# Moving operands of TensorE read in alternating 16-column pieces, and moved by 128 bytes

## What was changed

`by_lines` gives an operand of 512 columns another order: columns 0 to 15, then 256 to 271, then 16 to 31, then 272 to 287, and so on. It is applied to the moving operand and to the output of all matmuls of the steps alike, so that each column of the result lands where it did; the operands of the last tile (192 columns) stay as they are. `lines_between` grows from 16 to 48 floats, which moves the tensors declared behind it (`relu_hi` to `gate_lo`) by 128 bytes; the weights stay where they were.

```diff
-        lines_between = sb("lines_between", [128, 16])
+        lines_between = sb("lines_between", [128, 48])
...
+            def by_lines(ap):
+
+                if ap.shape[1] < TILE:
+                    return ap
+                return ap.rearrange("p (j o e) -> p o j e", j=2, e=16)
+
             def with_hi(out_ap, w_hi, w_lo, v_hi, start):
 
+                out_ap, v_hi = by_lines(out_ap), by_lines(v_hi)
                 pe.matmul(out_ap, w_hi, v_hi, start=start, stop=False, skip_group_check=True)
                 pe.matmul(out_ap, w_lo, v_hi, start=False, stop=False, skip_group_check=True)
 
             def with_lo(out_ap, w_hi, v_lo, stop):
 
-                return pe.matmul(out_ap, w_hi, v_lo, start=False, stop=stop, skip_group_check=True)
+                return pe.matmul(by_lines(out_ap), w_hi, by_lines(v_lo), start=False, stop=stop, skip_group_check=True)
...
-                        mm = pe.matmul(t_banks(a)[:, k, :], hw[:, 2 * a.pair + k], a_t[:, a.slot, 0:a.width()],
+                        mm = pe.matmul(by_lines(t_banks(a)[:, k, :]), hw[:, 2 * a.pair + k], by_lines(a_t[:, a.slot, 0:a.width()]),
                                        start=True, stop=True)
...
-                        pe.matmul(y1_ps[:, 0:b_.width()], lin[:], a_t[:, b_.slot, 0:b_.width()], start=not opening, stop=False,
+                        pe.matmul(by_lines(y1_ps[:, 0:b_.width()]), lin[:], by_lines(a_t[:, b_.slot, 0:b_.width()]), start=not opening, stop=False,
                                   skip_group_check=True)
```

## The program it belongs to

```python
def mab(q, kv):
    s = scale * (q @ kv.transpose(0, 2, 1))
    s = s - s.max(-1, keepdims=True)
    a = np.exp(s)
    a /= a.sum(-1, keepdims=True) + 1e-09
    return a @ kv
x = mab(x, mab(I, x))                    # I: 32 inducing points
h = x @ w_in                             # first layer
x = (np.maximum(h, 0) + alpha * np.minimum(h, 0)) @ w_out
h = x @ w_in2                            # second layer
return (h * np.cos(h)) @ w_out2
```

## Baseline

| What | Before |
|---|---|
| time, median of 3 | 972.85 us |
| profiled execution, its own time | 970.95 us |
| its span | 969.2 us |
| TensorE matmul busy | 949.2 us (98%) |
| weight load busy | 770.4 us (79%) |
| VectorE / ScalarE / GpSimd busy | 783.8 / 791.9 / 522.9 us |
| TensorE in the chain that ended last | 93% |

### One profiled run, no edit

How to read it: one execution, slowest core, us unless ns; L and a number is a source line. 1 busy time by engine, 2 the same in 40 slices (tenths; PEclk the granted TensorE clock), 3 DMA queues, 4 the chain that set the end, 5 groups by cost and what they waited for, 6 DMA issues and landing times.

```text
span 969.2 us, 14110 instructions
## 1 busy us (share of the span) xinstructions
PE 949.2 (98%) x4524; PEld 770.4 (79%) x4524; DVE 783.8 (81%) x784; ACT 791.9 (82%) x884; POOL 522.9 (54%) x276
## 2 busy tenths in 40 slices
PE   7889999999999999999999999999999999999996
PEld 5657888888888888888888888888888888888885
DVE  4777888788888888888788888788888888888775
ACT  4468888888888888888888888888888888888885
POOL 0364655565565465455555555565565465455565
PEclk9999999999999999999999999999999999999999
DMA  9300001001001001001001001001001001000000
GB/s 329 111 1 12 12 13 23 12 12 22 11 11 22 11 11 22 11 11 22 12 11 22 11 11 22 10 12 22 10 12 22 9 13 21 8 15 15 1 12 16
DMA packets 73835, 23.24 MB, mean 24 GB/s; under 512 B 58048, under 2 KB 69456, under 8 KB 73552
## 3 DMA queue, kind: packets, MB, share of 16 engines
q1 hardware_dynamic: 73728, 22.87, 9.4%
q10 hardware_dynamic: 80, 0.02, 0.0%
HBM read 10.61 MB, written 6.39 MB: 18 GB/s over the span
## 4 chain that ended last, share of the span: by engine, by line
PE 93%; DVE 2%; ACT 2%; POOL 1%; issue 1%; DMA 1%; SPq 0%; ACTq 0%; DVEq 0%; POOLq 0%
PE y_ps L407 18%; PE y_ps L402 18%; PE y_ps L403 18%; PE t_ps L574 9%; PE u_ps L402 9%; PE u_ps L407 9%; PE u_ps L403 9%; PE u_ps L432 1%; DVE relu_lo L919 1%; PE u_ps L420 1%; DMA x_nat<-in_x 1%; PE y_ps L594 1%; PE y_ps L478 1%; PE t_ps L420 1%; ACT turns L703 0%
## 5 line engine op out<-in xcount | busy, mean ns | idle before, releaser
L1057 POOL TENSOR_TENSOR gate_lo<-gate,gate_hi 128x1024 fp32r<-128x1024 f32 (+1 forms) x199 | 469.2, 2358 | 395.3 <-ACT gate_hi L723 395.3
L703 ACT ACTIVATE turns<-u_ps 128x1024 int32<-128x1024 f32 (+1 forms) x198 | 200.5, 1013 | 130.3 <-PE u_ps L407 128.9
L900 DVE SCALAR_TENSOR_TENSOR angle<-turns,u_ps 128x1024 f32<-128x1024 int32 (+1 forms) x198 | 236.4, 1194 | 79.2 <-ACT turns L703 78.1
L945 DVE SCALAR_TENSOR_TENSOR gate<-u_ps,angle 128x1024 f32<-128x1024 f32 (+1 forms) x197 | 237.8, 1207 | 70.8 <-ACT angle L697 68.0
L919 DVE SCALAR_TENSOR_TENSOR relu_lo<-t_ps,relu_hi 128x1024 fp32r<-128x1024 f32 (+1 forms) x195 | 231.7, 1188 | 2.6 <-ACT relu_hi L709 2.6
L697 ACT ACTIVATE angle<-angle 128x1024 f32<-128x1024 f32 (+1 forms) x200 | 207.5, 1038 | 1.0 <-DVE angle L900 0.8
L723 ACT ACTIVATE gate_hi<-gate 128x1024 fp32r<-128x1024 f32 (+1 forms) x199 | 207.0, 1040 | 1.2 <-DVE gate L945 1.1
L709 ACT ACTIVATE relu_hi<-t_ps 128x1024 fp32r<-128x1024 f32 (+1 forms) x195 | 194.9, 1000 | 2.9 <-PE t_ps L574 2.9
L402 PE MATMUL y_ps<-gate_hi,wo_hi 128*128 128x512 f32 (+1 forms) x398 | 153.9, 388 | 0.9 <-DVE out_stage L890 0.9
L402 PE MATMUL y_ps<-relu_hi,wo_hi 128*128 128x512 f32 (+1 forms) x402 | 154.7, 386 | 0.0
L403 PE MATMUL y_ps<-relu_hi,wo_lo 128*128 128x512 f32 (+1 forms) x402 | 154.1, 384 | 0.0
(11 more groups left out here) (143 smaller groups left out, 766.8 us busy)
## 6 DMA issues: line engine op xcount, KB each, us to landing
out<-out_stage SPq DMA_DIRECT2D x96, 64.0 KB, 2.2
x_nat<-in_x SPq DMA_DIRECT2D x11, 512.0 KB, 9.3
a_t<-a_turned SPq DMA_DIRECT2D x352, 16.0 KB, 1.8
wi<-in_moe_w_in SPq DMA_DIRECT2D x2, 1024.0 KB, 14.9
x_nat<-in_x SPq DMA_DIRECT2D x2, 256.0 KB, 2.8
a_t<-a_turned SPq DMA_DIRECT2D x12, 8.0 KB, 1.7
x_nat<-in_x SPq DMA_DIRECT2D x1, 96.0 KB, 10.7
out<-out_stage SPq DMA_DIRECT2D x4, 24.0 KB, 1.9
```

Source lines behind the costliest of these rows:

```text
L703: act.activation(turns[:, c.ring, :, 0:c.width()], u_banks(c), ACT.Identity, bias=0.25).then_inc(turns_set, 1)
L900: dve.scalar_tensor_tensor(out=angle[:, c.ring, :, 0:wide], in0=turns[:, c.ring, :, 0:wide], scalar=0.25, in1=u_banks(c), op0=ALU.subtract ...
L945: dve.scalar_tensor_tensor(out=gate_of(e), in0=u_banks(e), scalar=TWO_PI, in1=angle[:, e.ring, :, 0:e.width()], op0=ALU.mult, op1=ALU.mult ...
L1057: pool.tensor_tensor(lo[:, 0:n], gate_of(g)[:, 0:n], hi[:, 0:n], ALU.subtract).then_inc(gate_lo_set, 1)
```

## Timing with the edit

The kernel now needs 4.4% more time.

The changed kernel takes 1015.91 us (median; 1015.43 to 1016.81) against 973.56 us in the same comparison: a ratio of 1.0442, 95% interval 1.0419 to 1.0465. It is slower by 4.4%. The profiled execution took 1015.86 us, with a span of 1014.1 us.

A forecast was written before the change was run, and what follows sets the result against it. The prediction took TensorE's matmul stream as the bound: 3,840 matmuls of full tiles, each about 2.5 ns shorter, save 9.6 us, giving 963 us from 972.85 us. The range was 925 to 992 us.

The forecast's parts named there:

- the stream of matmuls is the limit: TensorE, busy 300.00 us from 400 to 700 us: a gap removed between matmuls shortens the span almost one to one.
- the head and the last tile would stay: Start of the kernel and its last tile of 192-column matmuls: claimed to stay as they were.
- The step that failed: 512-column matmuls of full tiles: alternation hides part of neighbouring-piece reads, about 2.5 ns less each, 9.6 us over 3,840.
- The remaining 13 ns: Each 512-column matmul, 227 ns against 213 ns: about 32 clocks of something else, at most about 50 us over 3,840 matmuls.
- The share of the weights: Part of the 13 ns laid to the weight change, inferred from 192-column matmuls losing 30 ns; if all, nothing moves.
- The rival: Full-tile matmuls: each jump costs a clock or meets a weight read; 25 us added, about 998 us; slower had chance 0.30.

## Afterwards

### Why the prediction was wrong

The prediction was 963 us, in 925 to 992 us, with a chance of 0.47 for faster and 0.30 for slower. The kernel took 1015.91 us.

**The main cause.** TensorE sets the time, and it pays for reading its moving operand from SBUF in pieces. With the operands left in their old place and only the order changed, the kernel took 1016.15 us; with only the reads in that order and the writes natural, 1016.88 us. In the middle of the kernel a matmul of 512 columns costs 239.6 ns instead of 228.0, and 11.6 ns times 3,840 matmuls of full tiles are 44.5 us; the span has grown by 44.9 us.

**What held.** That the stream of matmuls is the limit, so that a change in its spacing passes almost one to one to the end, was right: 300 of 300 us busy before and after, at the same granted clock of 1.00. That the head and the last tile would stay was right too: the first 40 us hold 414 matmuls in both kernels, and the 192-column matmuls, which keep their order, are 110 ns apart in both.

**The step that failed.** Matmuls of 512 columns were 227 ns apart in a step, 213 ns being the columns at 2.4 GHz. The remaining 13 ns were about one clock per 16 columns, and the prediction took it as likeliest that they came partly from reading neighbouring pieces one after the other, so that the alternation would hide 2.5 ns of them. This term had the wrong sign: the alternation added 13 ns within a step and 11.6 ns in the mean. No row had shown that the alternation hides anything. That 13 ns are 32 clocks and that a matmul has 32 pieces of 16 columns was an agreement of two numbers, not a measurement. The natural order was the fastest, at either place (228.0 and 232.7 ns); every order in pieces was slower: 236.6 ns with 16 of them, 239.8 with 32, 243.1 with 64.

**The share of the weights.** The other share of the 13 ns was given to the weights, because matmuls of 192 columns, 110 ns apart with 80 ns of columns, lose 30 ns. That was a right reading of the short matmuls and does not carry over to the long ones. With 32 instead of 128 weight columns in 18 of the 20 products of a step, a weight load fell from 188 to 110 ns and matmuls of 192 columns came 90 ns apart; but a matmul of 512 columns still took 231 ns in natural order and 239.8 ns in the alternating one. The Trainium skill ("TensorE: Matmul & The Clock Gate", section "Step-by-step: what each phase is for") says that weights have a read port of their own and that loading them takes no read bandwidth from the running matmul. The runs with 512 columns agree in so far as fewer weight reads made none of them faster.

**The rival had the direction, at half the size.** The prediction gave, as the strongest way to slower, a clock for each jump, and priced it at half of 13 ns: 25 us and 998 us. A whole clock for each of 32 jumps would have been 13 ns, and the spacing within a step grew by 13 ns. The stated range ended at 992 us, below the prediction's own price for this rival, although slower had a chance of 0.30. But one clock per jump does not hold for other pieces: pieces of 32 columns cost 1004.17 us where it gives 994, and pieces of 8 cost 1028.85 us where it gives 1,067.

**The shift was left unpriced.** The prediction mentioned the new place of the operands and gave it no term. The shift by 128 bytes alone took 989.88 us, 1.8% more than before. In the changed kernel it adds nothing, since the alternating order takes the same time at both places.

**Lines of memory.** The Trainium skill, "Advanced Engine Details and Errata", section "SBUF Cachelines", gives a line of SBUF 16 bytes and full speed to accesses that hit a line more than once. By that rule a piece of 64 bytes, four whole lines, is read as fast as a long run. The measured 239.8 against 228.0 ns say that it is not. The section "PSUM Cachelines" of the same page of the Trainium skill says that any non-contiguous pattern slows a matmul significantly, and that two consecutive elements should be contiguous for best throughput. The first sentence is not borne out by pieces of 64 bytes: with only the writes in pieces the kernel took 991.62 us, against 989.88 us with the shift alone, and the spacing was 232.7 ns in both. The second is met by these pieces of 16 elements, so the runs agree with it, but none of them breaks it.

**What stays open.** The runs show that the price lies in the read, that the pieces cause it, and that neither the distance of the jumps (128 or 1,024 bytes) nor the weight reads set it. How a first 16 pieces cost 8.6 ns and each doubling 3.3 ns more is not explained, nor why 128 bytes cost 4.7 ns in natural order, nor what the 13 ns above the 213 ns of the columns are in the natural order itself. Other shifts, and pieces longer than 32 columns, were not tried.

### What to carry to other kernels

Where TensorE's stream of matmuls is the limit, leave the moving operand contiguous: even pieces of 128 bytes cost 3% here, and the price sat on the read from SBUF, while pieces of 64 bytes on the PSUM side were free here. Give the place of an operand and the order of its reads a run each before changing both: each alone cost time here (18 and 44 us), and together they cost no more than the larger. An unexplained rest of a matmul's time that divides evenly by a number of pieces is a question for a run, not yet a cause.

### What the runs showed of the hardware

- A matmul of 512 columns of fp32r at the full granted clock does not come at its 213 ns (512 columns at 2.4 GHz) in any run here: 228.0 ns at best in the mean, 232.7 ns with the moving operands 128 bytes further on, 239.8 ns in pieces of 16 columns.
- The same shift changes nothing once the read is in pieces of 16 columns: 239.8 ns at the old place and 239.6 ns at the new one.
- A quarter of the weight columns made the weight load shorter (188 to 110 ns) and the matmul in natural order slightly longer (228.0 to 231.1 ns), while matmuls of 192 columns came closer together (110 to 90 ns).
